# Two chained expert layers: reordered loads, pads, gates and extra matmuls between the layers

### What is the reference?

```python
for t in range(S):                                  # attention, S = 768
    state = f[:, :, t, :, None] * state + einsum('bhd,bhe->bhde', k[:, :, t], v[:, :, t])
    y[:, :, t] = einsum('bhd,bhde->bhe', q[:, :, t], state)
x = y as 3072 rows of 384
# layer 0
e = argmax(normed(x) @ normed(emb).T / tau);  gate = softmax at e
x = gate * (relu(x @ w1[e]) @ w2[e])
# layer 1
skip = x @ w_skip > 0;  e = argmax(x @ w_gate);  gate = softmax at e
out = x;  out[skip] = x + gate * (relu(x @ w1[e]) @ w2[e])
```

### What does the change do?

Seven edits, all at the entry to a layer.

```diff
 # SP, start of layer 1
                 pad(0)
+                if m == 1:
+                    pad(1)
 ...
-                sp.wait_ge(f["xt"], KD)
-                sp.wait_ge(pads_in[1], 16)
-                for k in range(MIXED_SLOTS):
-                    sp.wait_ge(row_sent[k], rows_there)
-                settle(sp)
-                sp.dma_start(xs[:], rows_at(0, 3)).then_inc(rows_again, 16)
 ...
                             load_w1(1, e_next)
-                            pad(e_next)
+                            with sp.If(e > 0):
+                                pad(e_next)
+                        with sp.If(u < 1):
+                            sp.wait_ge(pads_in[1], 32)
+                            for k in range(MIXED_SLOTS):
+                                sp.wait_ge(row_sent[k], rows_there)
+                            settle(sp)
+                            sp.wait_ge(f["residual"], 2)
+                            sp.dma_start(resid[:], rows_at(0, 3)).then_inc(rows_again, 16)
+                            settle(sp)
 # PE
-            JUNK_A, JUNK_B, JUNK_C = (2, 2), (5, 4), 1
+            JUNK_A, JUNK_B, JUNK_C = (2, 2), (3, 4), 1
 ...
                     def first_rows():
-                        pe.wait_ge(plan_ready[0], 1)
-                        settle(pe)
                         keep_warm(bank_a, JUNK_B[0])
 ...
+                    pe.wait_ge(plan_ready[0], 1)
+                    last = total_units(pe, 0)
                     over_experts(pe, 0, unit_mixed, first_rows)
-                    last = total_units(pe, 0)
 ...
                     rank(g, last + 1, MIXED_SLOTS, ps_rank_u, ps_count_u)
+                    settle(pe)
+                    for i in range(16):
+                        pe.matmul(ps_take[0][:, 0:SLOTS * P], zeros[:], ones[:].rearrange("p (o x) -> p o x", o=1).to_broadcast((P, SLOTS, P)),
+                                  start=False, stop=False, skip_group_check=True)
 # ACT, each unit of layer 1, kf == 3
                             act.wait_ge(s["row"], SLOTS * u + 3)
-                            act.wait_ge(rows_again, 16)
                             act.activation(resid[:], xs[:], ACT.Copy).then_inc(s["residual"], 1)
 # DVE, last unit of layer 0: place_rows(rows_first=False) and the four `placed` become
+            def place_late(ch, u):
 ...
+                ch.link(dve.tensor_tensor(slot_e[:, 0:nt, :], ps_rank_u, next_slot[:].to_broadcast((P, nt, E)), ALU.add))
+                ch.link(dve.tensor_tensor(slot_e[:, 0:nt, :], slot_e[:, 0:nt, :], onehot_b[:, 0:nt, :], ALU.mult))
+                ch.link(dve.tensor_reduce(cols[:, 3, 0:nt], slot_e[:, 0:nt, :], AX.X, ALU.add))
+                for slot in range(nt):
+                    dve.tensor_scalar(placed[:, slot, :], position[:], cols[:, 3, slot:slot + 1], None, ALU.is_equal).then_inc(late_placed, 1)
+                make_gates(ch, u)
+                dve.tensor_scalar(slot_idx[:, 0:nt], cols[:, 3, 0:nt], BIG, None, ALU.add).then_inc(g["slot"], 1)
+                ch.link(dve.tensor_tensor(next_slot[:, 0, :], next_slot[:, 0, :], ps_count_u[:, 0, :], ALU.add))
 # DVE, each unit of layer 1, before finish_row
                     dve.wait_ge(s["residual"], u + 2)
+                    dve.wait_ge(rows_again, 16)
```

More of the change, by code:

```diff
@@ L1861, in keep_mixed, with make_gates @@
                 ch.link(dve.tensor_copy(kept[0:HB, SLOTS, :], more))
-            def place_rows(ch, u, rows_first=True):
-                g = gs[1]
+            def make_gates(ch, u):
                 nt = MIXED_SLOTS
                 total = cols[:, 2, 0:nt]
-                dve.wait_ge(g["exp"], u + 1)
+                dve.wait_ge(gs[1]["exp"], u + 1)
                 ch.link(dve.tensor_reduce(total, expd[:, 0:nt, :], AX.X, ALU.add))
@@ L1872, in place_rows @@
                 ch.link(dve.reciprocal(row_send[:, :, GATE], total))
-                if rows_first:
-                    dve.wait_ge(fs[0]["row"], MIXED_SLOTS * u + 7)
+            def place_late(ch, u):
+                g = gs[1]
+                nt = MIXED_SLOTS
+                dve.wait_ge(g["onehot"], u + 1)
+                dve.wait_ge(g["rank"], u + 1)
+                ch.link(dve.tensor_tensor(slot_e[:, 0:nt, :], ps_rank_u, next_slot[:].to_broadcast((P, nt, E)), ALU.add))
[6 more added lines that the diff above has]
+                ch.link(dve.tensor_tensor(next_slot[:, 0, :], next_slot[:, 0, :], ps_count_u[:, 0, :], ALU.add))
+            def place_rows(ch, u):
+                g = gs[1]
+                nt = MIXED_SLOTS
+                make_gates(ch, u)
+                dve.wait_ge(fs[0]["row"], MIXED_SLOTS * u + 7)
                 dve.wait_ge(g["onehot"], u + 1)
@@ L1928, in _ @@
                     pick_rows(ch, last)
-                    place_rows(ch, last, rows_first=False)
-                    for slot in range(MIXED_SLOTS):
-                        dve.tensor_scalar(placed[:, slot, :], position[:], cols[:, 3, slot:slot + 1], None, ALU.is_equal).then_inc(late_placed, 1)
+                    place_late(ch, last)
                     make_plan(ch, 1)
```

### What does the profiler show before the change?

One profiled execution on the slowest core, in us unless ns is written; L12 is line 12 of the kernel. 1 busy time (PEld: TensorE's weight loads), 2 busy tenths in 40 slices (PEclk: granted clock), 3 DMA queues, 4 the chain that ended last, 5 costly groups with the idle time before them and its releaser, 6 DMA issues.

```text
span 661.7 us, 15544 instructions
## 1 busy us (share of the span) xinstructions
PE 622.9 (94%) x4919; PEld 584.4 (88%) x4920; DVE 429.1 (65%) x929; ACT 313.6 (47%) x526; POOL 179.7 (27%) x218
## 2 busy tenths in 40 slices
PE   7999999999459999999999999995989999999997
PEld 6888888888359999999999999994989999999997
DVE  6887998989538484756565665745655556447752
ACT  3576677776223444343434343432643535436640
POOL 8322225434540013313131415054211010111111
PEclk9999999999769999999999999997999999999999
DMA  9999968651237072736252645512577455465610
GB/s 154 148 201 205 212 125 170 144 116 57 91 132 257 7 272 66 253 95 218 76 211 75 230 142 167 205 57 96 164 269 233 137 192 168 142 236 179 207 37 25
DMA packets 145114, 102.08 MB, mean 154 GB/s; under 512 B 106319, under 2 KB 135994, under 8 KB 145072
## 3 DMA queue, kind: packets, MB, share of 16 engines
q1 hardware_dynamic: 137904, 88.81, 50.1%
q0 software_dynamic: 7168, 12.73, 5.3%
HBM read 80.26 MB, written 30.68 MB: 168 GB/s over the span
## 4 chain that ended last, share of the span: by engine, by line
PE 79%; DVE 10%; issue 5%; DMA 3%; ACT 1%; POOL 1%; SPq 1%; DVEq 0%; POOLq 0%
PE bank_a L1084 7%; PE bank_a L1085 7%; PE bank_a L1086 7%; PE banks_y L1095 4%; PE banks_y L1094 4%; PE banks_y L1093 4%; PE bank_b L870 2%; PE bank_b L1084 2%; PE banks_y L948 2%; PE bank_b L1085 2%; PE bank_b L1086 2%; PE banks_y L940 2%; PE banks_s L927 2%; PE banks_s L1106 2%; PE bank_b L1093 2%
## 5 line engine op out<-in xcount | busy, mean ns | idle before, releaser
L1555 DVE TENSOR_TENSOR w_lo<-raw_w,w_hi 128x768 fp32r<-128x768 f32 x128 | 115.0, 951 | 32.7 <-ACT w_hi L1243 32.7
L1243 ACT ACTIVATE w_hi<-raw_w 128x768 fp32r<-128x768 f32 x128 | 99.1, 836 | 9.9 <-issue 9.9
L1084 PE MATMUL bank_a<-x_hi,w_hi 128*128 128x384 f32 (+2 forms) x288 | 97.7, 339 | 1.7 <-DVE x_lo L1892 0.7
L1085 PE MATMUL bank_a<-x_lo,w_hi 128*128 128x384 f32 (+2 forms) x288 | 95.4, 331 | 0.0
L1086 PE MATMUL bank_a<-x_hi,w_lo 128*128 128x384 f32 (+2 forms) x288 | 95.3, 331 | 0.0
L748 POOL DMA_INDIRECT sorted_rows<-row_send,slot_idx x32 | 34.0, 1062 | 186.0 <-DVE slot_idx L1881 178.5
L758 POOL DMA_INDIRECT out<-row_send,out_idx x24 | 24.4, 1016 | 167.3 <-DVE row_send L1950 154.0
L1084 PEld LDWEIGHTS bank_a<-x_hi,w_hi 128*128 128x128 f32 x288 | 54.1, 188 | 6.8 <-issue 4.1
L1452 ACT ACTIVATE h_hi<-bank_a 128x384 fp32r<-128x384 f32 (+1 forms) x48 | 21.6, 450 | 72.5 <-PE bank_a L1086 72.5
L1085 PEld LDWEIGHTS bank_a<-x_lo,w_hi 128*128 128x128 f32 x288 | 54.2, 188 | 0.6
L1086 PEld LDWEIGHTS bank_a<-x_hi,w_lo 128*128 128x128 f32 x288 | 54.1, 188 | 0.7
(11 more groups left out here) (299 smaller groups left out, 1530.5 us busy)
## 6 DMA issues: line engine op xcount, KB each, us to landing
raw_w<-in_moe_w SPq DMA_DIRECT2D x30, 1536.0 KB, 7.4
sorted_rows<-pad_row SPq DMA_DIRECT2D x9, 582.0 KB, 3.9
raw_f<-in_f_logit SPq DMA_DIRECT2D x32, 144.0 KB
raw_k<-in_k SPq DMA_DIRECT2D x32, 144.0 KB, 3.9
raw_q<-in_q SPq DMA_DIRECT2D x32, 144.0 KB, 4.3
raw_v<-in_v SPq DMA_DIRECT2D x32, 144.0 KB, 3.7
xs<-sorted_rows SPq DMA_DIRECT2D x10, 388.0 KB, 3.8
xs<-sorted_rows SPq DMA_DIRECT2D x6, 582.0 KB, 4.5
```

The source lines that it names most:

```text
L1084: pe.matmul(bank, hi, x_hi[:, kd, 0:size], start=(kd == 0), stop=False)
L1085: pe.matmul(bank, hi, x_lo[:, kd, 0:size], start=False, stop=False)
L1243: act.activation(w_hi[:, sl, :], raw_w[:, sl, :], ACT.Copy).then_inc(w_split_hi, 1)
L1555: dve.tensor_tensor(w_lo[:, sl, :], raw_w[:, sl, :], w_hi[:, sl, :].bitcast(F32), ALU.subtract).then_inc(w_split_lo, 1)
```

### How long did it take before?

| what | before |
|---|---|
| median time | 664.67 us |
| profiled execution: time / span | 663.45 us / 661.7 us |
| TensorE matmuls (PE) busy | 622.9 us, 94% of the span |
| VectorE (DVE) / ScalarE (ACT) / GpSimd (POOL) busy | 429.1 / 313.6 / 179.7 us |
| mean granted TensorE clock | 0.975 of full |
| PE in the chain that ended last | 79% |

### What was predicted before the run?

PE was taken to bound both hand-overs. Second unit's rows and gaps -1.8 us, late adds -0.2, layer 0's entry +0.6 summed to -1.4 us: 663.3 us, range 660.3 to 666.2 us.

### Faster or slower?

Run time stayed within half a per cent, up by 0.24%.

The changed kernel takes 665.79 us (median of 20 runs) against 664.25 us before (20 runs): 1.0024 times the time before, 95% interval 1.0014 to 1.0035. It is 1.6 us slower (1.0024 x 664.25), where 663.3 us and a gain of 1.4 us were forecast. The time lies inside the stated range (660.3 to 666.2 us), but on the other side of the kernel before.

What follows compares the result with a forecast made beforehand.

Steps and rivals of the forecast that it cites:

- starts the warm-up about 2 us later; twenty matmuls fewer give nearly 2 us back: Layer 0's entry: waiting for the plan ahead of PE's path delays the warm-up, fewer matmuls nearly offset it; 0.6 us charged.
- the strongest way to the other side: Layer 0's entry: whole path follows the plan, warm-up starts about 193 us, first rows 3 us later, 666.5 us; no own chance.
- The 12.45 us of idle time in issue: Layer 0's entry: PE needed 12.45 us in issue before the warm-up, with the plan there at 181.3 us.
- The rows of layer 1's second unit: Layer 1's second unit: second area's pad some 10 us earlier, so 1.5 us of PE's 1.67 us wait for rows goes.
- The 0.3 us of gaps behind: Behind the wait for layer 1's second unit's rows: 0.3 us of small gaps were expected to go too.
- The late adds: Between the layers: sixteen more matmuls delay the adds about 1 us but keep PE at work, saving 1.2 us; net 0.2 gained.
- The half of the clock's 2.3 us: Late adds: half clock cost some 2.3 us; the sixteen matmuls were counted on to save half, 1.2 us.
- The gates computed behind the slots: Before the late adds: gains nothing, since the first placing column is ready about 3 us early and PE's own path ends last.

### Why was the prediction wrong?

**The main cause.** TensorE now waits for the plan ahead of its loop over the experts, not inside the loop's first body. Its path to the warm-up matmuls then ends as late as the rows arrive, so the warm-up stands in front of rows that are there: this costs the 1.6 us. The moved wait with its fewer warm-up matmuls, put alone into the kernel before, gave a ratio of 1.0023 to it (1.5 us slower), against 1.0024 for the whole change. Undone alone in the changed kernel, it took the time back to 664.17 us, ratio 0.999. With the moved wait kept and only the warm-up matmuls taken out of the changed kernel it was 664.36 us, ratio 0.9995, so the late path costs little by itself. The path is late because of two branches on TensorE's queue that take about 4 and 5 us. Before, they ran from 177.3 us on, beside the making of the plan; after, they begin at 183.9 us, behind it. The warm-up started at 188.41 and 188.52 us in the two traces with the wait inside, and at 192.35 to 193.51 us in the three that have it ahead and still warm up. The moved wait and the twenty matmuls fewer were not run apart from each other.

**The step that failed: "starts the warm-up about 2 us later; twenty matmuls fewer give nearly 2 us back", with 0.6 us charged.** The warm-up came 3.8 to 5.0 us later, not 2. Twenty matmuls fewer do make the warm-up some 2 us shorter at half clock (an estimate: the 30 took 3.15 us), but that makes up for only 2 of these 3.8 to 5.0 us. Here the rows were there at about the time at which the warm-up began, so the 30 that were left held them back until they were through (193.51 to the first transpose at 196.66). The first expanding matmul, the first product of layer 0 with w1, lagged by 2.3 to 3.6 us in the traces. The prediction named just this as the strongest way to the other side, with a start at 193 us and the rows taken 3 us later, but gave it no chance of its own and left its time, 666.5 us, outside its range.

The 12.45 us of idle time in issue were the path's length: the plan was written at 181.3 us, 7.2 us before the warm-up, so the plan was not what TensorE waited for last. The length of each branch, read from the queue's own rows in the trace before, would have shown it: 10.5 us in the two branches alone, nearly all of the path, which a wait put ahead of them holds back. After the change it was 12.2 us from the plan to the warm-up instead of 7.2, hence 5 us later and not 2.

**The rows of layer 1's second unit: 1.5 us of a wait of 1.67 expected to go, plus 0.3 behind it.** The mechanism was right and the size half of it. The pad of the second area no longer ends the wait, which went from 1.67 to 0.90 us; from layer 1's first expanding matmul to that take the time went from 15.00 to 14.20 us. The rest stayed because SyncE now stands for ScalarE's copy before it issues the residual's load at 477.76 us, and reaches the issue of the second unit's rows at 481.36 us, 3.6 us later. The 0.3 us of gaps behind did not come: from that take to the end the changed kernel's trace took 0.3 us longer, not less (the lag grew from 2.57 us to the 2.9 us of the spans).

**The late adds: sixteen more matmuls ahead of them, 0.2 us net expected.** Their cost in start was smaller than the 1 us charged: from the first matmul of the ranks (the slots of the last unit's rows) to the adds' start took 7.01 us in the changed kernel and 6.64 us before. TensorE's queue reached its long branch there at 459.0 us, 1.7 us after that first matmul (1.6 us before), while the sixteen were still at work until 460.24 us. So their 2.76 us ran beside the queue's own path and hardly held it up. The half of the clock's 2.3 us that the prediction counted on is not shown: with the sixteen alone taken out of the changed kernel the ratio was 1.0021, against 1.0024 with them.

**The gates computed behind the slots: right that nothing is gained.** The four placing columns took 3.33 us on VectorE instead of 2.34, beside GpSimd's work, but the adds still began on TensorE's own path (4.04 us in issue). The row sends came 2.2 us later in relation to the rest (463.83 us, against 458.02 us before plus the 3.6 us by which all else lagged there), and the residual's load, which needs them, was issued behind ScalarE's copy (done at 477.73 us), not behind them.

**What stays open.** The lag is 2.3 to 3.6 us in single traces, while the timed runs give 1.5 us (the entry alone) to 2.3 us (undone alone). Whether the edits between the layers gain anything was not settled: with them alone the interval runs from 1.7 us faster to 0.4 us slower. That the long branches wait for code is the reading of a page, with which the instruction transfers within them agree (one or two of 16 KB in each); no run tested it.

### What carries over to other kernels?

A wait belongs behind everything on its engine that doesn't need it: if a queue shows long branches, loop entries or register loads, let them run beside the producer and wait at the last moment. Idle time put down to "issue" is not free time; read the queue's own rows there before moving anything in front of it. Warm-up matmuls belong where there is something left to wait for. Here the data was there first, and the 30 of them cost 1.9 us.

### What did the runs show of the hardware?

The same kind of branch on TensorE's queue took 0.07 us where it fell through into its body and 3.8 to 6.6 us in three places where it jumped over one. A jump alone doesn't make it long: the branch over the body for small units took 0.33 us between the layers. Within each long one, and not within that short one, the DMA queues show one or two instruction transfers of 16 KB. The two long ones at the entry to layer 0 were 4.27 and 6.25 us before, 4.07 and 4.97 us after, 4.42 and 6.64 us with the entry undone, so their length changes with their place in time. Between the layers the branch over the body for large units took 4.62 us before and 4.80 us after, which is most of TensorE's path from the ranks to the late adds (6.64 and 7.01 us).

By the granted clock of 1 us stretches, TensorE's clock rose 3.4 us after the warm-up's start in the kernel before (188.52 to 191.9 us), but 4.7 to 5.2 us after it in four other traces (in the changed kernel 193.51 to about 198.7 us). There the 30 matmuls, 3.2 us long, ended before it rose. The Trainium skill, TensorE: Matmul & The Clock Gate, section "Part 1: The HAM clock gate", says that the moment of this change is not the same from run to run; the spread of these traces, one of each kernel, agrees.

Matmuls without use to the result did not reliably save the work behind them from the lower clock. Between the layers it fell at 454.7 us in the kernel before, 1.0 us after the ranks' first matmul. With the sixteen matmuls and the old entry it fell at 459.4 us, 1.0 us ahead of the adds, and rose again at 466.2 us: 5.8 us of the adds at half clock, against 4.7 us before. Over the six traces it fell 5.7 to 7.6 us after the ranks' first matmul with the sixteen, and 0.7, 1.0 and 3.6 us after it without them.
